# Reordering the attention stage: an early first product, key decay shared with ScalarE, later loads and search pieces

### What is the reference?

```python
# 1: attention with a decaying state, B=4, H=8, S=768, D=64
for t in range(S):
    state = gamma[None, :, None, None] * state + np.einsum('bhd,bhe->bhde', k[:, :, t], v[:, :, t])
    y[:, :, t] = scale * np.einsum('bhd,bhde->bhe', q[:, :, t], state)
# 2: experts; E=8, F=1024, every expert takes at most N/E = 384 rows
logits = x @ w_gate
for idx in np.argsort(-logits.flatten()):      # greedy: a row goes to its best expert that is open
    ...
h = np.maximum(x[mask] @ w1[e], 0.0)
out[mask] = h @ w2[e]
# 3: MLP, d_ff = 2048
h = x @ w_in
g = np.maximum(h, 0.0) + np.log1p(np.exp(-np.abs(h)))
return g @ w_out
```

### What was edited?

- In the first turn of chunk 1 TensorE runs 40 fillers, then the product of chunk 0, then the scores of chunk 1, then the parts with the state. `outputs` is split in two for this. The fillers before all else go from 30 to 36, and the 20 behind each of the first two scores are gone.
- The mask is loaded in two halves with a semaphore each. The gate rows are waited for only where they are used, and VectorE's two small casts move behind the masks of chunk 2.
- The gate columns are loaded behind chunk 3's second half. Of the q table only chunk 1's part is loaded; ScalarE makes the others from it.
- Heads 4 to 7 of the keys' decay go to ScalarE (four activations of 128x64 a tile).
- Tiles with c = 0, 2 and 4 have three gate products on GpSimd (before: c = 0 and 5).
- For the last tile ScalarE copies the turned row ahead of the dots of tile 22.
- The pieces of the search in round 0 sit at quarters 10, 13, 16, 19, 22, 25, 27 and 30 (before: 8, 11, ... 29).

```diff
-    in_first = [per_step * 2 + 3 * n for n in range(len(in_expert))]
+    in_first = [per_step * 2 + 2 + 3 * n for n in range(len(in_expert) - 2)] + in_expert[-1:]
+    in_first.insert(-1, in_first[-1] - 3)
...
         def pool_experts(n):
-            return 3 if n % NCH in (0, NCH - 1) else 2
+            return 3 if n % NCH in (0, 2, 4) else 2
...
-            keep_busy(30, Y_BANKS[2])
+            keep_busy(36, Y_BANKS[2])
             for n in range(NT + 3):
-                if n < NT:
-                    scores(n)
-                    if n < 2:
-                        keep_busy(20, Y_BANKS[2])
-                if 1 <= n <= NT:
-                    outputs(n - 1)
+                if n == 1:
+                    keep_busy(40, Y_BANKS[2])
+                    y_product(0)
+                    scores(1)
+                    with_state(0)
+                else:
+                    if n < NT:
+                        scores(n)
+                    if 1 <= n <= NT:
+                        y_product(n - 1)
+                        with_state(n - 1)
...
+            def next_table(c):
+                if c == 2:
+                    w.wait_ge(ld_qtab, 16)
+                    w.wait_ge(ld_const, 16)
+                else:
+                    w.wait_ge(qtab_made, NPAIR * (c - 2))
+                for a in range(NPAIR):
+                    e.activation(qtab[:, c, a, :], qtab[:, c - 1, a, :], ACT.Copy,
+                                 scale=per_chunk[:, a:a + 1]).then_inc(qtab_made, 1)
+            def decay_keys(n):
+                c = n % NCH
+                k = attention_parts(n)[2].rearrange("p (h d) -> p h d", h=H)
+                w.wait_ge(ld_kv[n % RING], 16 * (n // RING + 1))
+                w.wait_ge(ld_ktab, 16)
+                if n >= 2:
+                    chunk_read(w, n - 2)
+                for h in range(KEY_ACT, H):
+                    e.activation(kdec[:, n % 2, h, :], k[:, h, :], ACT.Copy,
+                                 scale=ktab[:, c, h:h + 1]).then_inc(keys_by_act, 1)
+            def keep_dots(m):
+                n_dve = E - pool_experts(m)
+                for x in range(n_dve, E):
+                    i = (x - n_dve) % 2
+                    made_dots[0] += 1
+                    w.wait_ge(products, made_dots[0])
+                    e.activation(product[:, i], product[:, i], ACT.Copy, accum_out=logits[:, x, m:m + 1]).then_inc(act_dots, 1)
             for n in range(NT + 3):
                 if 1 <= n <= NT:
                     keep_rows(n - 1)
+                if n < NT and n % NCH < NCH - 1:
+                    decay_keys(n)
+                if 1 <= n <= NCH - 2:
+                    next_table(n + 1)
...
                     e.copy(rowT[:, m % 2].rearrange("p k i -> p (k i)"), psum[:, Y_BANKS[m % 3], :]).then_inc(rowT_kept, 1)
                     if m == NT - 1:
+                        keep_dots(m - 1)
...
-                elif 2 <= n < NT + 2:
...
+                elif 0 <= m < NT - 2:
+                    keep_dots(m)
...
-                        e.tensor_tensor(kdec[:, n % 2], k.rearrange("p (h d) -> p h d", h=H),
-                                        ktab[:, c, :].unsqueeze(2).to_broadcast([P, H, Dh]), ALU.mult).then_inc(decayed, 1)
+                        e.tensor_tensor(kdec[:, n % 2, 0:KEY_ACT], k.rearrange("p (h d) -> p h d", h=H)[:, 0:KEY_ACT],
+                                        ktab[:, c, 0:KEY_ACT].unsqueeze(2).to_broadcast([P, KEY_ACT, Dh]),
+                                        ALU.mult).then_inc(decayed, 1)
```

More of the change, by code:

```diff
@@ L47, in tables @@
     n_tile = B * n_chunk
+    per_chunk = np.repeat(gamma ** P, Dh).reshape(n_pair, 2 * Dh).T
     small = {
+        "per_chunk": per_chunk,
         "ident": np.eye(P),
@@ L170, in build @@
         GATE_ON_PE = (0, 1, NT - 1)
-        ld_mask = sem("ld_mask")
+        KEY_ACT = 4
+        ld_mask = [sem(f"ld_mask{i}") for i in range(2)]
+        ld_ktab = sem("ld_ktab")
         ld_const = sem("ld_const")
+        ld_rows = sem("ld_rows")
         ld_gate = sem("ld_gate")
-        ld_qtab = [sem(f"ld_qtab{c}") for c in range(NCH)]
+        ld_qtab = sem("ld_qtab")
         ld_qk = [sem(f"ld_qk{i}") for i in range(RING)]
@@ L187, in build @@
         state_clear = sem("state_clear")
+        qtab_made = sem("qtab_made")
         decayed = sem("decayed")
+        keys_by_act = sem("keys_by_act")
         scored = sem("scored")
@@ L249, in build @@
         ident = small[:, at["ident"][0]:at["ident"][1]]
+        per_chunk = small[:, at["per_chunk"][0]:at["per_chunk"][1]]
         prefer = small[:, at["prefer"][0]:at["prefer"][1]]
@@ L498, in load_kv @@
                 e.dma_start(chunk[:, n % RING, CH // 2:CH], qkv[n, :, CH // 2:CH]).then_inc(ld_kv[n % RING], 16)
-            def load_qtab(c):
-                e.dma_start(qtab[:, c], c_qtab.rearrange("p (c a b) -> p c a b", c=NCH, a=NPAIR)[:, c]).then_inc(ld_qtab[c], 16)
             load_qk(0)
-            e.dma_start(mask[:], c_mask.rearrange("p (a b) -> p a b", a=2)).then_inc(ld_mask, 16)
-            e.dma_start(small[:], c_small).then_inc(ld_const, 16)
[L507 to L512, removed]
+            for half in range(2):
+                e.dma_start(mask[:, half], c_mask.rearrange("p (a b) -> p a b", a=2)[:, half]).then_inc(ld_mask[half], 16)
+            load_kv(0)
+            e.dma_start(ktab[:], c_ktab.rearrange("p (a b) -> p a b", a=NCH)).then_inc(ld_ktab, 16)
+            load_qk(1)
+            e.dma_start(small[:], c_small).then_inc(ld_const, 16)
+            w.wait_ge(ld_mask[1], 16)
+            e.dma_start(qtab[:, 1], c_qtab.rearrange("p (c a b) -> p c a b", c=NCH, a=NPAIR)[:, 1]).then_inc(ld_qtab, 16)
             load_kv(1)
@@ L515, in sync_program @@
             load_qk(2)
-            load_qtab(2)
+            e.dma_start(gate_rows[:], gate).then_inc(ld_rows, 16)
             w.wait_ge(ld_qk[1], 16)
@@ L530, in sync_program @@
                     load_kv(n + RING - 1)
-                    if n + RING - 1 < NCH:
-                        load_qtab(n + RING - 1)
+                    if n == 0:
+                        w.wait_ge(ld_kv[RING - 1], 16)
+                        e.dma_start(gate_cols[:].rearrange("p e d -> p (e d)"), gate_c.partition_broadcast(P)).then_inc(ld_gate, 16)
                 elif n < NT:
                     load_raw(n - (NT - RING + 1), w_mlp[FM - 1 - (n - (NT - RING + 1))])
-                if n == 0:
-                    e.dma_start(gate_cols[:].rearrange("p e d -> p (e d)"), gate_c.partition_broadcast(P)).then_inc(ld_gate, 16)
             for n in range(RING - 1, KEPT):
@@ L581, in scores, with y_product @@
                 mm.then_inc(scored, 1)
-            def outputs(n):
+            def y_product(n):
                 c = n % NCH
@@ L595, in outputs, with with_state @@
                                   start=h == 0, stop=c == 0 and h == H - 1, skip_group_check=True)
+                if c == 0:
+                    mm.then_inc(y_ready, 1)
+            def with_state(n):
+                c = n % NCH
+                _, _, _, v = attention_parts(n)
+                y_bank = Y_BANKS[n % 3]
                 if c > 0:
@@ L601, in outputs @@
                                       start=False, stop=a == NPAIR - 1, skip_group_check=True)
-                mm.then_inc(y_ready, 1)
+                    mm.then_inc(y_ready, 1)
                 if c < NCH - 1:
                     w.wait_ge(decayed, decays_upto(n))
+                    w.wait_ge(keys_by_act, (H - KEY_ACT) * states_upto(n))
                     if n > 0:
@@ L615, in gate_turn @@
                 w.wait_ge(row_out, n + 1)
-                w.wait_ge(ld_const, 48)
+                w.wait_ge(ld_const, 16)
                 for k in range(KD):
@@ L623, in gate_product @@
                 w.wait_ge(rowT_kept, gates_upto(n))
+                w.wait_ge(ld_rows, 16)
                 for k in range(KD):
@@ L847, in keep_low @@
                 e.copy(kept_half(m)[2], psum[:, kept_bank(m), :]).then_inc(kept_split, 1)
-            dots = 0
+            def next_table(c):
+                if c == 2:
+                    w.wait_ge(ld_qtab, 16)
+                    w.wait_ge(ld_const, 16)
+                else:
[3 more added lines that the diff above has]
+                                 scale=per_chunk[:, a:a + 1]).then_inc(qtab_made, 1)
+            made_dots = [0]
+            def decay_keys(n):
+                c = n % NCH
+                k = attention_parts(n)[2].rearrange("p (h d) -> p h d", h=H)
[13 more added lines that the diff above has]
+                    e.activation(product[:, i], product[:, i], ACT.Copy, accum_out=logits[:, x, m:m + 1]).then_inc(act_dots, 1)
             for n in range(NT + 3):
@@ L953, in vector_program @@
             e.memset(ones[:], 1.0).then_inc(ones_set, 1)
-            w.wait_ge(ld_const, 48)
-            e.tensor_copy(before[:], small[:, at["before"][0]:at["before"][1]])
```

(12 more changed lines are left out.)

### Where does the old version spend its time?

One profiled execution on the slowest core, in us unless ns is written; L12 is line 12 of the kernel. 1 busy time (PEld: TensorE's weight loads), 2 busy tenths in 40 slices (PEclk: granted clock), 3 DMA queues, 4 the chain that ended last, 5 costly groups with the idle time before them and its releaser, 6 DMA issues.

```text
span 1032.2 us, 17048 instructions
## 1 busy us (share of the span) xinstructions
PE 1005.1 (97%) x6145; PEld 902.7 (87%) x6145; DVE 732.0 (71%) x2509; ACT 517.2 (50%) x1052; POOL 159.2 (15%) x146
## 2 busy tenths in 40 slices
PE   8999888899999999999999999999999999999997
PEld 7999744788889889988998889988998999989996
DVE  2899978877788778877887788778877643454321
ACT  1466645435463546354635463546354635453543
POOL 3799901000010002000200010001000110011001
PEclk9999989999999999999999999999999999999999
DMA  9888624510142014201330133013301340033000
GB/s 343 316 284 279 229 83 143 194 42 1 68 148 71 1 62 139 87 1 62 124 103 1 62 119 106 1 62 98 129 1 62 100 161 26 1 112 113 1 1 31
DMA packets 30276, 102.31 MB, mean 99 GB/s; under 512 B 3952, under 2 KB 4080, under 8 KB 30064
## 3 DMA queue, kind: packets, MB, share of 16 engines
q1 hardware_dynamic: 26352, 88.63, 25.8%
q0 software_dynamic: 3840, 12.59, 3.8%
HBM read 88.62 MB, written 12.58 MB: 98 GB/s over the span
## 4 chain that ended last, share of the span: by engine, by line
PE 83%; POOL 8%; DVE 4%; DMA 2%; issue 2%; ACT 1%; SPq 0%; POOLq 0%; DVEq 0%
PE psum L731 26%; PE psum L733 25%; PE psum L732 25%; POOL product L1299 4%; POOL kdec L1289 1%; POOL qdec L1285 1%; PE psum L593 1%; PE psum L662 1%; DMA rows_io<-x_rows,tok 1%; PE psum L724 1%; PE psum L579 1%; DVE hits L1019 1%; DMA chunk<-qkv 1%; PE psum L651 1%; PE psum L705 0%
## 5 line engine op out<-in xcount | busy, mean ns | idle before, releaser
L1231 DVE SCALAR_TENSOR_TENSOR soft<-psum,soft 128x384 f32<-128x384 f32 x128 | 71.1, 556 | 129.4 <-ACT soft L912 128.8
L731 PE MATMUL psum<-mT_hi,kept 128*128 128x384 f32 x416 | 145.5, 350 | 0.0
L733 PE MATMUL psum<-mT_hi,kept 128*128 128x384 f32 x416 | 140.1, 337 | 0.0
L732 PE MATMUL psum<-mT_lo,kept 128*128 128x384 f32 x416 | 139.9, 336 | 0.0
L908 ACT ACTIVATE soft<-psum 128x384 f32<-128x384 f32 x128 | 63.0, 492 | 133.1 <-PE psum L733 133.1
L733 PE MATMUL psum<-kept,a_lo 128*128 128x512 f32 x312 | 123.6, 396 | 0.0
L732 PE MATMUL psum<-kept,a_hi 128*128 128x512 f32 x312 | 123.1, 395 | 0.0
L731 PE MATMUL psum<-kept,a_hi 128*128 128x512 f32 x312 | 122.0, 391 | 0.0
L1312 POOL DMA_INDIRECT rows_io<-x_rows,tok x24 | 25.2, 1050 | 577.0 <-DVE tok L1197 572.1
L918 ACT CAST a_hi<-soft 128x384 fp32r<-128x384 f32 x128 | 65.7, 513 | 92.7 <-DVE soft L1231 92.7
L731 PE MATMUL psum<-xT_hi,wa_hi 128*128 128x384 f32 x256 | 89.8, 351 | 0.4 <-DVE xT_lo L1204 0.4
(11 more groups left out here) (159 smaller groups left out, 2270.8 us busy)
## 6 DMA issues: line engine op xcount, KB each, us to landing
w_raw<-w_expert SPq DMA_DIRECT2D x64, 512.0 KB, 3.6
chunk<-qkv SPq DMA_DIRECT2D x48, 512.0 KB, 6.0
w_raw<-w_mlp SPq DMA_DIRECT2D x37, 512.0 KB, 3.5
x_rows<-row SPq DMA_DIRECT2D x24, 256.0 KB, 2.9
gate_cols<-gate_c SPq DMA_DIRECT2D x1, 2048.0 KB, 10.7
qtab<-c_qtab SPq DMA_DIRECT2D x5, 256.0 KB, 7.0
mask<-c_mask SPq DMA_DIRECT2D x1, 512.0 KB, 5.2
rows_io<-x_rows,tok POOLq DMA_INDIRECT x24, 3.5
```

The lines of the kernel that those rows point to most:

```text
L731: e.matmul(o, lh, rh, start=start, stop=False, skip_group_check=True)
L732: e.matmul(o, lh, rl, start=False, stop=False, skip_group_check=True)
L733: return e.matmul(o, ll, rh, start=False, stop=stop, skip_group_check=True)
L1231: e.scalar_tensor_tensor(out=q, in0=psum[:, work_bank(("step", s)), 0:CAP], scalar=0.0, in1=q, op0=ALU.max, op1=ALU.add).then_inc(soft_don ...
```

### How fast was the old version?

| | before |
|---|---|
| time, median of 3 runs | 1032.26 us (1030.66 to 1033.69) |
| profiled execution | 1034.13 us, its span 1032.2 us, granted clock 0.988 |
| TensorE (PE) matmul busy | 1005.1 us, 97% |
| VectorE (DVE) busy | 732.0 us, 71% |
| ScalarE (ACT) busy | 517.2 us, 50% |
| GpSimd (POOL) busy | 159.2 us, 15% |
| DMA moved | 102.31 MB, mean 99 GB/s |

### What was predicted before the run?

In attention VectorE has no idle time, GpSimd paces the chain and TensorE is close behind. Terms of -2, -3, -1.5 and -0.5 made about -7, cut to -6 for TensorE's little room: 1026 us, between 1021 and 1032.

### Faster or slower?

New time over old: 1.0057, so slower.

| | before | after |
|---|---|---|
| time, median of 5 runs each | 1033.36 us (1030.66 to 1035.91) | 1039.9 us (1036.91 to 1040.65) |
| ratio to before, 95% interval | | 1.0057 (1.0037 to 1.0077) |
| profiled execution, its span | 1034.13, 1032.2 us | 1040.2, 1038.4 us |
| mean granted clock of the profiled execution | 0.988 | 0.985 |

What follows compares the result with a forecast made beforehand.

Steps and rivals of the forecast that it cites:

- The early product: Start of attention: chunk 0's product ahead of chunk 1's scores, with the mask in halves, waits for less; -2 us.
- The prediction's other side: Attention tiles: ScalarE's four activations, 0.36 us each, delay the state product about 0.8 us a tile; 1039 us; slower given 0.09.
- Five gate dots fewer on VectorE: Attention: five of 120 dots go from VectorE to GpSimd, 0.63 us each; -3 us.
- The end of attention: Last tile: row copied ahead of the last dots, so most of the 1.89 us gate product runs beside them; -1.5 us.
- The later search pieces: Round 0: at most the 1.8 us TensorE waited once for a tally, perhaps a new wait; -0.5 us.

### Why was the prediction wrong?

The main cause: the start is earlier, but the change makes TensorE stop twice in 25 to 43 us, where it had no wait before: 3.59 us for chunk 4's load and 1.64 us for ScalarE's copy of the gate logits. Each stop is followed by a stretch at half clock, and row 5 is stored at 53.93 us where it was 43.07. With the copy alone put back ahead of the new work on ScalarE the kernel's ratio to the kernel before fell from 1.0057 (1.0037 to 1.0077) to 1.0001 (0.9982 to 1.0020); with the wait in the load queue taken out as well it was 0.9983 (0.9967 to 0.9999). The wait in the load queue, put into the kernel before by itself, made the ratio 1.0044 (1.0013 to 1.0075); taken out of the changed kernel by itself it left 1.0022 (0.9992 to 1.0053), which is not clear of the 1.0057. So the copy's place is shown to cost most of the loss, and the load's share in the changed kernel is not measured apart.

**The early product, forecast at -2: the step that failed first.** The prediction put chunk 0's product ahead of chunk 1's scores and took the start for a chain of TensorE's work that waits "for scores, mask and filler only". It left the loads out. The 2 us were there at first: row 2 was stored at 25.87 us in place of 28.09. But where TensorE came for chunk 4 early, it had to wait until 27.5 us: with the wait in the load queue taken out it began chunk 4's scores at 27.49, after waiting 1.3 us, and in the kernel before with only later search pieces at 27.52, after 0.43 us. The kernel before itself began them at 27.88. So, as an estimate from these three, an earlier product could keep some 0.4 us there; the changed kernel, whose chunk 4 landed later still, began at 29.31. The 16 DMA engines are at their full share in 25 to 30 us, 1.03 before and 0.98 after.

**The load of the gate columns was left out of the sum.** The changed kernel's load queue waits 4.9 us for chunk 3's second half before it issues the 2 MB of gate columns, which stand ahead of chunk 4's load as they did before. DMA moved 212 GB/s in 15 to 20 us, where it had been 426, and chunk 4's first half, issued at 18.92 us, took 10.34 us. The Trainium skill, page "DMA: Bandwidth & Descriptors", section "Queues, rings and completion order", says that each DMA engine consumes a queue's descriptors in ring order; the trace agrees, with 10.34 us for a 512 KB load behind those 2 MB against a median of 5.9. The order alone did no harm in the kernel before; the pause ahead of it, as its only change, made TensorE wait 2.6 us and row 4 5.8 us late.

**ScalarE's share of the decay was priced right and placed wrong.** The prediction's other side gave each of ScalarE's small activations 0.36 us, measured 0.34, and had them delay every tile by 0.8 us, which made 1039 us. That is near the 1039.9 measured, but by chance: from row 5 to row 23 the changed kernel takes 82.52 us against 83.90, and the profile shows no wait of TensorE for decayed keys there. The activations cost where they stand: with the table they put 1.06 + 1.27 us ahead of the gate logits' copy, which TensorE needs before it reuses the bank for the product of tile 4. With fillers that kept the clock up through the load's wait, this wait still came, 1.9 us, and the clock fell behind it to 0.50.

**The price of a wait was missed.** The prediction took a wait at its own length. The two waits are 3.59 + 1.64 us, the loss to row 5 is 10.86. Behind the first, chunk 4's scores and the rest of tile 3 took 9.2 us in place of 4.9; behind the second, tile 4's product and state parts took 7.1 in place of 3.8, nearly all of it with the granted clock at 0.50. An estimate from these rows: 5.2 us of waits and 7.6 of slow matmuls, less the 2.2 by which TensorE was ahead, make 10.6. The Trainium skill, page "TensorE: Matmul & The Clock Gate", section "What's actually happening", says that the throttled clock is the default state and that activity releases it. The trace agrees in that the clock falls after a wait (1.00 to 0.50 behind 3.59 us). How it comes back is not shown: with the wait in the load queue taken out, the profile has TensorE busy 5.00 of 5.00 us in two stretches from 30 to 40 us, and the clock was 0.50 in both.

**Five gate dots fewer on VectorE, forecast at -3: half.** The reading that VectorE has no idle time was right, but only from row 5 to row 23; there it lost three of the five dots, 3 x 0.63 = 1.9 us, and 1.38 were measured (1.0 to 1.4 in all six traces of the changed kernel and its variants). The other two belong to tile 2, at the start, and tile 22, at the end.

**The end of attention, forecast at -1.5: +0.75.** The turned row of the last tile is copied before the last dots, as read, but tile 22's third product on GpSimd can start only when ScalarE has summed the first, at 138.46 us, and ScalarE then makes its last dot and two casts (140.68) before it copies the logits at 141.71.

**The later search pieces, forecast at -0.5: -3.5 in the traces, some 2 of it their own.** The prediction saw one wait of 1.8 us for a tally to gain from. That wait hardly shrank, to 1.7 us in three parts; what went is another, 1.7 us for VectorE's a_lo. In the trace of the kernel before the clock also fell, to 0.84 and 0.82 in 195 to 205 us, behind the tally's wait; in the trace of the kernel before with only the wait in the load queue added, where the pieces and the tally's wait are the same, it stayed at 1.00, and the stretch was 1.5 us shorter. Put into the kernel before by themselves the later pieces gave 1029.76 us against 1033.57, ratio 0.9965 (0.9937 to 0.9993).

**What stays open.** The two stops don't add up: with the wait in the load queue alone taken out the kernel took 1037.05 us, with the copy alone put back 1032.52. How much each costs depends on where the clock falls in an execution, and one profile shows one execution: in the one with the copy put back the clock fell at chunk 2, before the moved copy had run at all, and TensorE didn't wait for chunk 4. That the copy's place costs time is shown by the times; by which path is not. With both mended, three of ten executions took 1027.25 to 1028.39 us at a mean clock of 0.993 or 0.994, and the kernel before took 1030.82 to 1032.05 in its six at 0.993 beside it. That is some 3.5 us, and the search pieces alone gave 3.8, so the rest of the change seems to gain little; but no run tried the rest without the pieces, and none put the old start back by itself.

### What carries over to other kernels?

Before moving work earlier on an engine, look at what feeds it in that stretch: where the transfers are at their full share, an early engine waits, and a wait can cost several times its length if the clock falls behind it. When an engine takes on new work, look in its program order for the small copy that others wait for, and keep that copy ahead; the busy share doesn't show it. A pause in the load queue (here a large load held back, with small ones that are needed sooner behind it) is read from the time from issue to landing and from the stretch in which the transfers fall off, and belongs in the sum like a row of compute. And before a gap between two traces is put down to a change, look whether the clock fell in only one of them.

### What did the runs show of the hardware?

Short waits were followed by long stretches at half clock. Behind a wait of 1.3 us for chunk 4 the granted clock went from 1.00 to 0.50, and it stayed there for some 20 us of nearly unbroken matmuls.

The length of a wait alone doesn't tell whether the clock falls. A wait of 1.77 us for chunk 2 left it at 1.00 in the profile of the changed kernel, and one of 1.9 us at the same place in another run was followed by 0.50. In the kernel before, a wait of 2.28 us for chunk 1 was followed by 0.50 in 11 to 14 us; with only the later search pieces added, one of 2.35 us at the same place left it at 1.00.

Executions of one kernel spread along with their mean clock: ten of the changed kernel without the wait in the load queue have mean clocks of 0.982 to 0.992 and times of 1041.37 to 1031.96 us, and fifty of the kernel before 0.983 to 0.993 and 1042.41 to 1030.58 us, about 1 us for each 0.001 of the mean clock.
